# Adding a causal mask in PSUM: by a TensorE matmul or by a VectorE add

## The edit

The last matmul of a tile's scores (identity times a 128x128 tile of 0 and -1e9, accumulated in PSUM) goes. VectorE adds that tile to the last 128 columns of the scores in PSUM, and its maximum waits for that add. The identity in fp32r goes, and with it two memsets and one select on GpSimd at the start.

```diff
-        ident_r = sb("ident_r", [P, P], fp32r)
-        future = sb("future", [P, P], fp32r)
+        future = sb("future", [P, P])
...
-            g.memset(ident_r[:, :].bitcast(mybir.dt.float32), 0.0)
...
-            g.memset(px[:, 0, 0:P], 0.0)
...
-            g.affine_select(out=ident_r[:, :], in_=px[:, 0, 0:P], pattern=[[-1, P]], **diag)
...
                     src = psum[:, B_SC[n % 2]:B_SC[n % 2] + 2, :].rearrange("p a c -> p (a c)")[:, 0:w]
+
+                    vec.tensor_tensor(src[:, w - P:w], src[:, w - P:w], future[:, :], ALU.add).then_inc(s["s_masked"], 1)
+                    dve.wait_ge(s["s_masked"], b * TILES + n + 1)
                     vec.tensor_reduce(nm[:, n:n + 1], src, AX.X, ALU.max, negate=True).then_inc(s["max_done"], 1)
...
                         ins = mm(bk[:, 0:w], q_swap[e // 2][:, e % 2, i * P:(i + 1) * P], qk[:, 1, e, c0:c0 + w],
-                                 start=False, stop=not has_diag)
-                        if has_diag:
-                            ins = mm(bk[:, diag:diag + P], ident_r[:, :], future[:, :], start=False, stop=True)
+                                 start=False, stop=True)
```

More of the change, by code:

```diff
@@ L372, in build_program @@
             proj_done proj_hi proj_lo gate_sub gate_exp gate_step
-            s_done max_done exp_done pt_done pt_act pt_dve av_done rs_fix scl_done
+            s_done s_masked max_done exp_done pt_done pt_act pt_dve av_done rs_fix scl_done
             share_done share_out ont_mul ont_hi ont_lo wo_done x1_done st_done ag_done eps_done rstd_done xn_done
@@ L488, in _ @@
             g.memset(ident[:, :], 0.0)
-            g.memset(ident_r[:, :].bitcast(mybir.dt.float32), 0.0)
             g.memset(causal[:, :], 1.0)
-            g.memset(future[:, :].bitcast(mybir.dt.float32), 0.0)
+            g.memset(future[:, :], 0.0)
             g.memset(zero, 0.0)
             g.memset(tiny, 1e-9)
-            g.memset(px[:, 0, 0:P], 0.0)
             g.memset(minus_half[:, :], -0.5).then_inc(s["consts_set"], 1)
@@ L498, in _ @@
             g.affine_select(out=ident[:, :], in_=ident[:, :], pattern=[[-1, P]], **diag)
-            g.affine_select(out=ident_r[:, :], in_=px[:, 0, 0:P], pattern=[[-1, P]], **diag)
             g.affine_select(out=causal[:, :], in_=causal[:, :], pattern=[[1, P]], compare_op=ALU.is_ge,
                             fill=0.0, base=0, channel_multiplier=-1)
-            g.affine_select(out=future[:, :], in_=px[:, 0, 0:P], pattern=[[-1, P]], compare_op=ALU.is_ge,
+            g.affine_select(out=future[:, :], in_=future[:, :], pattern=[[-1, P]], compare_op=ALU.is_ge,
                             fill=NEG, base=0, channel_multiplier=1).then_inc(s["consts_set"], 1)
@@ L1064, in mixture @@
                         bk = psum[:, B_SC[n % 2] + c0 // 512, :]
-                        diag = i * P - c0
-                        has_diag = 0 <= diag < w
                         ins = mm(bk[:, 0:w], qk[:, 0, e, i * P:(i + 1) * P], qk[:, 1, e, c0:c0 + w],
```

## What the kernel has to compute

```python
scores = scale * (q @ k.transpose(0, 2, 1))
causal = np.triu(np.ones((S, S), dtype=bool), 1)
scores = np.where(causal, -1000000000.0, scores)
scores = scores - scores.max(-1, keepdims=True)
a = np.exp(scores)
```

## Where the time went without the edit

| what | before |
|---|---|
| median time | 751.86 us |
| the profiled execution: time, span of its profile | 751.53 us, 749.9 us |
| granted TensorE clock, mean | 0.991 |
| TensorE matmul busy | 714.7 us (95%) |
| TensorE weight load busy (overlaps matmul) | 636.5 us (85%) |
| VectorE busy | 426.8 us (57%) |
| ScalarE busy | 256.4 us (34%) |
| GpSimd busy | 134.1 us (18%) |

### Its profile

The page is one execution under the profiler, slowest core; times in us unless marked ns, Lnnn a source line. Parts: engine busy times, 40 slices in busy tenths (PEclk is TensorE's granted clock), DMA queues, the critical chain, the costliest instruction groups (busy, mean ns, idle before and its releaser), DMA issues.

```text
span 749.9 us, 15836 instructions
## 1 busy us (share of the span) xinstructions
PE 714.7 (95%) x6320; PEld 636.5 (85%) x6320; DVE 426.8 (57%) x1093; ACT 256.4 (34%) x661; POOL 134.1 (18%) x192
## 2 busy tenths in 40 slices
PE   6784999999999999999999999999999999999998
PEld 5574967999898976899999996799989898789998
DVE  5973465366655666447566566645666566654222
ACT  1222565221211575322212366522212157542211
POOL 6969262010000002200000001211000000220000
PEclk9998999999999999999999999999999999999999
DMA  9998000006254300003453420000633030000000
GB/s 142 160 236 213 12 1 1 1 23 85 44 92 58 106 1 1 1 1 66 64 86 44 94 55 1 1 2 22 85 44 65 1 106 1 1 2 1 22 22 21
DMA packets 120135, 37.20 MB, mean 50 GB/s; under 512 B 114896, under 2 KB 115680, under 8 KB 120064
## 3 DMA queue, kind: packets, MB, share of 16 engines
q1 hardware_dynamic: 116320, 26.36, 22.7%
q0 software_dynamic: 3744, 9.85, 4.6%
HBM read 25.17 MB, written 4.72 MB: 40 GB/s over the span
## 4 chain that ended last, share of the span: by engine, by line
PE 79%; DVE 9%; ACT 3%; issue 2%; DMA 1%; POOL 1%; SPq 0%; POOLq 0%; DVEq 0%
PE psum L1144 21%; PE psum L1159 19%; PE psum L1048 6%; PE psum L1102 4%; PE psum L1119 4%; PE psum L1085 4%; PE psum L979 3%; PE psum L1068 2%; PE psum L1051 2%; PE psum L995 2%; PE psum L959 2%; DVE nm L855 2%; PE psum L1070 2%; DMA q_swap<-qk 1%; PE psum L1007 1%
## 5 line engine op out<-in xcount | busy, mean ns | idle before, releaser
L1144 PE MATMUL psum<-qk,w 128*128 128x256 f32 x1296 | 184.9, 287 | 0.0
L1159 PE MATMUL psum<-w,qk 128*128 128x384 f32 x864 | 178.9, 343 | 0.5 <-DVE x L912 0.5
L1144 PEld LDWEIGHTS psum<-qk,w 128*128 128x128 f32 x1296 | 168.1, 188 | 3.7 <-issue 1.9
L1159 PEld LDWEIGHTS psum<-w,qk 128*128 128x128 f32 x864 | 144.8, 188 | 4.6 <-issue 2.8
L905 DVE SCALAR_TENSOR_TENSOR qk<-psum,qk 128x256 fp32r<-128x256 f32 x144 | 60.8, 422 | 146.8 <-ACT qk L700 146.8
L700 ACT ACTIVATE qk<-psum 128x256 fp32r<-128x256 f32 x144 | 55.2, 384 | 230.4 <-PE psum L1144 230.4
L855 DVE TENSOR_REDUCE nm<-psum 128x1 f32<-128x640 f32 (+2 forms) x96 | 58.9, 617 | 32.5 <-PE psum L1073 31.7
L668 ACT ACTIVATE px<-psum,nm 128x640 f32<-128x640 f32 (+2 forms) x96 | 60.8, 634 | 32.2 <-DVE nm L855 31.9
L738 DVE TENSOR_TENSOR qk<-psum,qk 64x384 fp32r<-64x384 f32 (+1 forms) x88 | 48.9, 556 | 35.4 <-ACT qk L624 34.4
L624 ACT ACTIVATE qk<-psum 64x384 fp32r<-64x384 f32 (+1 forms) x88 | 42.9, 488 | 62.2 <-PE psum L1048 46.0
L1068 PE MATMUL psum<-qk 128*128 128x512 f32 (+3 forms) x128 | 46.8, 366 | 10.7 <-DMA q_swap<-qk 10.7
(11 more groups left out here) (125 smaller groups left out, 965.8 us busy)
## 6 DMA issues: line engine op xcount, KB each, us to landing
q_swap<-qk SPq DMA_DIRECT2D x32, 192.0 KB, 3.3
ld<-in_alpha_dram SPq DMA_DIRECT2D x24, 192.0 KB, 3.2
ld<-in_q_dram SPq DMA_DIRECT2D x24, 192.0 KB, 4.0
ld<-in_k_dram SPq DMA_DIRECT2D x24, 192.0 KB, 4.6
w_in<-in_moe_w_ch_dram POOLq DMA_DIRECT2D x6, 768.0 KB, 7.9
out_dram<-x POOLq DMA_DIRECT2D x18, 192.0 KB, 2.2
ldv<-in_v_dram SPq DMA_DIRECT2D x24, 96.0 KB, 4.3
ldv<-in_v_dram SPq DMA_DIRECT2D x24, 64.0 KB, 3.6
```

The costliest lines, as they stand in the source:

```text
L1144: ins = mm(bank(B_UP[m % 2], MT), w1[:, wa, kt, f * P:(f + 1) * P], xnt[:, xa, kt, c0:c0 + MT], start=kt == 0 and wa == xa == HI, stop=kt ...
L1159: ins = mm(bank(B_ACC[t], DM), hid(m)[:, ha, t * P:(t + 1) * P], w2[:, wa, f, :], start=f == 0 and ha == wa == HI, stop=f == FT - 1 and wa ...
```

## A guess before measuring

The prediction took TensorE to bound the kernel through most of the mixture. It summed 7 us more for adds less 4 us for removed matmuls to about 3 us slower: 755 us, range 749.5 to 760.

## Measured

The kernel now needs 1.6% more time.

The changed kernel takes 763.73 us (median of 4 runs, 762.59 to 764.23) beside 751.84 us before: a ratio of 1.0161, 95% interval 1.0147 to 1.0175. It is 11.9 us slower, outside the predicted range (749.5 to 760) and well beyond the predicted 755.

A forecast was written before the change was run, and what follows sets the result against it.

The forecast's parts named there:

- Most of it hides behind TensorE: Through most of the mixture, most of the 28 us of added VectorE time was to run hidden behind busy TensorE.
- Maxima hold 2% of the chain, some 24 to 26 of them, at 0.29 us about 7 us: Where maxima lie on the chain, the add lengthens it directly: 25 times 0.29 us, about 7 us slower.
- That gives back about 4 us: On TensorE's chain, about 54 removed mask matmuls at some 0.08 us each were to save about 4 us.
- VectorE's two stretches: The gate and near the mixture's end, twice per batch, where the chain was said to leave TensorE; no separate size given.
- The start: Memsets at the kernel's start fall ahead of a wait for loads and were worth at most 0.5 us.

## Review

### Why the prediction was wrong

The main cause: the 128x128 add lengthens serial work of VectorE and ScalarE that had run just beneath TensorE's pace, so this work takes TensorE's place on the chain. In the second batch's mixture VectorE and ScalarE hold 31.7 of the chain's 65.2 us, before 13.8 of 62.1. With the add on top of an otherwise unchanged kernel the time rose by 14.3 us (751.47 to 765.76); leaving the matmul out as well gave back 2.0 us, to 763.73.

- **"Most of it hides behind TensorE": this step failed.** The prediction saw TensorE busy without a gap and took a tile's maximum and exponential to have about a tile's time in hand. But an in-order list closed a ring ahead of the gate: add, maximum, exponential, ScalarE's copy of the values, VectorE's copy of the gate columns, next add. With the add it takes 2.575 us a tile. What it takes without the add shows where neither the matmul nor the add is there; from the timeline of VectorE in that kernel (start us, us, engine, line, operation; "idle before" in brackets):

```profile
262.83 0.16 DVE L844 COPY lg<-psum 128x4 f32<-128x4 f32 x1 [1.03 <-ACT x L620]
262.91 0.95 DVE L852 TENSOR_REDUCE nm<-psum 128x1 f32<-128x768 f32 x1
...
265.19 0.16 DVE L844 COPY lg<-psum 128x4 f32<-128x4 f32 x1 [1.00 <-ACT x L620]
265.27 0.81 DVE L852 TENSOR_REDUCE nm<-psum 128x1 f32<-128x640 f32 x1
...
267.33 0.16 DVE L844 COPY lg<-psum 128x4 f32<-128x4 f32 x1 [1.05 <-ACT x L620]
```

The gate copies (lg) are 2.36 us apart for a tile of 768 keys and 2.14 for one of 640, which alternate: 2.25 us on average, against TensorE's 2.46 before. The slack was 0.21 us a tile, and the add is worth 0.33. That is more than its 291 ns: without the add the maximum starts while the gate copy still runs (0.08 us into its 0.16), and with it the maximum starts only 0.02 us behind the end of the add. Opening the ring, by turning one wait so that VectorE's gate copy no longer stood behind ScalarE's exponential, took 6.1 us off the changed kernel (to 757.61) and nothing clear off the kernel before (751.85); in the second batch it was 1.51 and 0.19 us. That ring was to be read in the profile before: ahead of the gate its chain goes from the start of a maximum of 768 keys at 268.95 us through the exponential and the copy of the values to the start of the gate copy at 271.25, 2.30 us, which leaves little of TensorE's 2.46 us before any add is put in.

- **"Maxima hold 2% of the chain, some 24 to 26 of them, at 0.29 us about 7 us": the count failed more than the price.** One add measured 291 ns, and 0.33 us in the ring. But the 26 maxima on the chain before became 59 maxima and 59 adds. The adds' pieces on it add up to 13.6 us, 0.20 to 0.31 us each, and the wait of a maximum for its add adds some 0.02 us: about 15 us, between the 14.3 that the add cost on top of the kernel before and the 16.8 that it cost with the matmul gone (746.89 to 763.73). A chain of waits holds for the kernel that it was taken from; work beside it that was 0.2 us shorter per tile was not shown there and joined it with the add.

- **"That gives back about 4 us": right alone, wrong in the sum.** With neither matmul nor add the kernel took 746.89 us, 5.1 us under before. Beside the add the same removal gave only 2.0 us (2.4 with each kernel taken against its own runs of the kernel before), since TensorE waits for VectorE and ScalarE there. Gain and cost were summed as if the one did not take away the other.

- **VectorE's two stretches: right in place.** The gate and the end of the mixture did lose time, 0.66 and 1.37 us a batch. From the gate on about half of the cost is VectorE's queue and not the exponential's wait: with an add of the same size behind the maximum, 0.41 + 1.29 of the 0.66 + 2.07 us a batch that the add costs there stayed, and of the 1.29 some 0.4 (an estimate) came from hold-ups behind GpSimd, which the change itself does not have. Ahead of the gate 0.05 of 1.60 stayed.

- **The start: nothing shown.** Two memsets and a select fewer bring no gain that can be told apart: the first matmul waited 4.5 us for GpSimd's constants before and waits 4.4 us for the first load now.

The waits of TensorE show the same shift. Before, those for the norm (xn) came to 2.2 us, all behind the mixture, and those for the weighted values (ont) to 1.6 us. After (waited for, us in total, times, longest):

```profile
PE psum L1123 <- DVE xn L891: 5.9, 16, 0.5
PE psum L1114 <- POOL ont L582: 4.3, 8, 0.8
...
PE psum L1097 <- DVE lg L844: 3.3, 4, 0.8
...
PE psum L1065 <- ACT px L664: 2.3, 4, 0.6
```

The wait for the gate copy (lg) is the ring's end. The one for the exponential (px) falls near the end of the mixture, in the second batch at 305.89 us; neither was in the list before. Of the 16 waits for the norm, eight now lie in the mixture too. What stays open: the end of the mixture was not taken apart by a run. Seven adds lie on the chain there in the second batch (1.57 us), and TensorE's waits there for the norm, the weighted values and the exponential come to 2.6 us where they were 0.4, but how the stage's 1.37 us divide among them is not shown.

### What to carry to other kernels

Before work is moved from a busy engine to a half idle one, follow the ring that the work joins, from an instruction back to the same instruction of the next tile, through the order of each engine's queue and not only through the data, and compare its length with the busy engine's time per tile: VectorE was 57% busy here, and the ring had 0.21 us a tile in hand for an add worth 0.33. Price moved work at its full latency in front of whatever waits for it, and add the overlap that is lost where an instruction used to start before its neighbour ended. Do not count the busy engine's gain against it unless that engine still sets the pace afterwards: 5.1 us alone were 2.0 us beside the add.

### What the hardware showed beyond that

VectorE's add from two SBUF tiles is held up behind GpSimd. With the add moved behind the maximum, where it reads two SBUF tiles, its median was 283 ns, but 27 of the 96 took 0.34 to 2.55 us. Each of these began while a GpSimd operation ran and ended 0.14 to 0.15 us behind the end of one. The longest is in the first batch, where GpSimd splits weights. From the timeline of that kernel (start us, us, engine, line, operation):

```profile
105.50 3.46 POOL L544 TENSOR_TENSOR w<-w_in,w 128x1536 fp32r<-128x1536 f32 x1
106.55 2.55 DVE L856 TENSOR_TENSOR spare<-causal,future 128x128 f32<-128x128 f32 x1
108.92 0.77 POOL L583 TENSOR_TENSOR ont<-osum,ont 128x256 fp32r<-128x256 f32 x1
```

GpSimd's subtraction ended at 108.96, the add at 109.10. The Trainium skill ("SBUF — State Buffer", section "SBUF: two separate sides") says that a VectorE operation with two SBUF inputs and a GpSimd operation that reads SBUF share a port pair, which the one that starts first holds for its whole instruction while the other fully blocks; this trace agrees. The change's own add, with one input in PSUM, stayed between 272 and 300 ns over all 96, also for the 45 that ran beside a GpSimd operation.
